# Spreading x stores and weight pieces over head pairs, a last-tile copy on VectorE, and finer waits in the last group

**Profile.** One profiled execution on the slowest core, in us unless ns is written; L12 is line 12 of the kernel. 1 busy time (PEld: TensorE's weight loads), 2 busy tenths in 40 slices (PEclk: granted clock), 3 DMA queues, 4 the chain that ended last, 5 costly groups with the idle time before them and its releaser, 6 DMA issues.

```text
span 890.5 us, 16588 instructions
## 1 busy us (share of the span) xinstructions
PE 846.0 (95%) x4964; PEld 770.3 (87%) x4965; DVE 423.0 (48%) x929; ACT 351.6 (39%) x678; POOL 263.9 (30%) x269
## 2 busy tenths in 40 slices
PE   4999999998659999999999999899999999999997
PEld 3999999998548888888888888699999999999995
DVE  5777777776895826538874000145131312213120
ACT  4666667675654433344343443233211212122111
POOL 3433333543235545545655433301010100000000
PEclk9999999998859999999999999899999999999999
DMA  6656557882555636346665110423010100000001
GB/s 163 207 127 152 128 129 202 229 216 70 158 180 174 198 108 213 108 151 202 195 204 187 37 47 24 121 82 107 35 37 35 36 16 21 1 36 1 36 1 36
DMA packets 53126, 98.16 MB, mean 110 GB/s; under 512 B 23704, under 2 KB 27160, under 8 KB 53088
## 3 DMA queue, kind: packets, MB, share of 16 engines
q1 hardware_dynamic: 46048, 79.83, 30.8%
q0 software_dynamic: 3440, 11.27, 4.3%
q10 hardware_dynamic: 3600, 6.56, 2.0%
HBM read 79.67 MB, written 17.97 MB: 110 GB/s over the span
## 4 chain that ended last, share of the span: by engine, by line
PE 94%; DVE 2%; DMA 2%; ACT 1%; issue 1%; SPq 0%; ACTq 0%; DVEq 0%
PE m_psH L1404 16%; PE m_psY L1404 16%; PE o_psU L1652 9%; PE o_psU L1653 9%; PE o_psU L1654 9%; PE psO L868 7%; PE psT L846 5%; PE psS L823 3%; PE o_psD L1652 3%; PE o_psD L1653 3%; PE o_psD L1654 3%; PE psO L863 2%; PE psS L824 2%; PE m_psT L1431 2%; PE psT L878 2%; PE m_psX L1394 1%
## 5 line engine op out<-in xcount | busy, mean ns | idle before, releaser
L1404 PE MATMUL m_psH<-wexp,m_x_high 128*128 x400 | 103.9, 403 | 1.0 <-ACT m_x_high L1341 1.0
L720 ACT ACTIVATE prob<-negs,rowmin 128x128 f32<-128x128 f32 (+2 forms) x144 | 83.4, 580 | 39.7 <-DVE rowmin L548 22.3
L1404 PE MATMUL m_psY<-wexp,m_h_high 128*128 x400 | 97.9, 397 | 1.2 <-ACT m_h_high L1352 1.2
L1652 PE MATMUL o_psU<-x_high,wb_high 128*128 128x384 f32 x288 | 97.6, 339 | 0.0
L952 DVE TENSOR_TENSOR wexp<-raw,wexp 128x1024 fp32r<-128x1024 f32 x60 | 96.3, 1610 | 1.9
L1654 PE MATMUL o_psU<-x_high,wb_low 128*128 128x384 f32 x288 | 96.3, 334 | 0.0
L1653 PE MATMUL o_psU<-x_low,wb_high 128*128 128x384 f32 x288 | 96.2, 334 | 0.0
L1300 POOL TENSOR_TENSOR m_h_low<-hT,m_h_high 128x512 fp32r<-128x512 f32 x48 | 74.7, 1577 | 72.1 <-ACT hT L1353 72.1
L1404 PEld LDWEIGHTS m_psH<-wexp,m_x_high 128*128 128x128 f32 x400 | 74.6, 192 | 16.7 <-issue 1.6
L1404 PEld LDWEIGHTS m_psY<-wexp,m_h_high 128*128 128x128 f32 x400 | 73.4, 188 | 16.1 <-issue 1.4
L1243 DVE CAST wexp<-raw 128x1024 fp32r<-128x1024 f32 x56 | 51.6, 921 | 71.5 <-PE m_psY L1404 71.4
(11 more groups left out here) (192 smaller groups left out, 1796.0 us busy)
## 6 DMA issues: line engine op xcount, KB each, us to landing
raw<-in_w SPq DMA_DIRECT2D x64, 512.0 KB, 4.9
qk_raw<-in_qk SPq DMA_DIRECT2D x64, 288.0 KB, 4.3
ys_dram<-y ACTq DMA_DIRECT2D x25, 256.0 KB, 2.0
vT_sb<-in_vT SPq DMA_DIRECT2D x16, 288.0 KB, 3.8
raw<-in_wf SPq DMA_DIRECT2D x6, 768.0 KB, 4.5
v_sb<-in_v SPq DMA_DIRECT2D x32, 128.0 KB, 2.5
out_rows_dram<-out_rows SPq DMA_DIRECT2D x16, 256.0 KB, 2.0
x_dram<-xall SPq DMA_DIRECT2D x3, 768.0 KB, 5.6
```

The costliest lines, as they stand in the source:

```text
L720: nc.scalar.activation(prob[b][:, 0:keys_of[b]], negs[b][:, :], ACT.Exp, bias=rowmin[b][:, :], scale=-1.0).then_inc(exp_done, 1)
L1404: return nc.tensor.matmul(out, rows[:, c, :], cols, start=start, stop=stop)
L1652: nc.tensor.matmul(out, ah, bh, start=(c == 0), stop=False)
```

**Old kernel.**

- time, median of 3 (all): 890.19 us (886.77, 890.19, 890.87)
- profiled execution: its time, its span: 892.33 us, 890.5 us
- PE busy: 846.0 us (95%)
- DVE, ACT, POOL busy: 48%, 39%, 30%
- granted TensorE clock, mean: 0.977
- chain that ended last: PE 94%; DVE 2%; DMA 2%; ACT 1%; issue 1%
- one `o_psD` product in the chain, 880 to 886 us: 0.23 us
- PE waits for `kl<-cum_dram`: 13.9 us in two, 11.9 us of it before the first pair

**Computes.**

```python
def reference(q, k, v, f, moe..., moe2...):
    # attention: batch 4, 8 heads, 576 positions, head size 64; causal, with a decay from f
    cum = np.cumsum(np.log(np.clip(f, 1e-4, 1.0)), axis=-1)
    scores = scale * (q @ k.T) + cum[:, None] - cum[None, :]        # masked above the diagonal
    x = softmax(scores) @ v                                         # -> x: 2304 rows of 512
    # first expert layer: each row goes to one of 8 experts
    e, gate = argmax / softmax weight of normalized(x) @ normalized(emb).T / tau
    y = gate * (np.maximum(x @ w1[e], 0) @ w2[e])                   # 512 -> 1024 -> 512
    # second layer, the same weights for all rows
    h = np.maximum(np.maximum(y @ v1, y @ v2), y @ v3)              # 512 -> 768
    return h @ w_out                                                # 768 -> 512
```

**Change tried.** Three edits. The three half-width stores of x at pair n = 4 become two at n = 4 and one at n = 5, and the first expert's piece 3 is loaded at n = 3 together with piece 2, where it was at n = 4. The last tile's copy of `psY` goes from ScalarE to VectorE, and its store from ScalarE's queue to SyncE's. In the last group, the first tile's second products wait for each low part in turn, where they waited for all six.

```diff
-                if n == 4:
-                    sp.wait_ge(x_done, NP + 2 * n)
-                    for m in range(3):
+                if n in (4, 5):
+                    sp.wait_ge(x_done, NP + 8)
+                    for m in range(2 * (n - 4), min(2 * (n - 4) + 2, 3)):
                         store_blocks(sp, BS + 3 * m, BS + 3 * m + 3, 0, DM // 2)
...
-                if 1 <= n <= d.QW:
-                    load_expert(sp, d, 0, 0, n - 1)
+                for q in {1: (0,), 2: (1,), 3: (2, 3)}.get(n, ()):
+                    load_expert(sp, d, 0, 0, q)
...
             for i in range(2):
                 load_output_piece(sp, d, i)
+            sp.wait_ge(y_copied, NT)
+            sp.wait_ge(y_stored, 16 * (NT - 1))
+            sp.dma_start(d.ys_dram[(NT - 1) * P:NT * P, :], y[:, (NT - 1) % 2, :]).then_inc(y_stored, 16)
...
+            dve.wait_ge(down_done, NT + 1)
+            dve.wait_ge(y_copied, NT - 1)
+            dve.wait_ge(y_stored, (NT - 2) * 16)
+            nc.vector.tensor_copy(y[:, (NT - 1) % 2, :], psY[:, :]).then_inc(y_copied, 1)
...
             h_copy(NT - 1)
-            y_copy(NT - 1)
...
-            def products(out, pairs):
+            def products(out, pairs, ready=None):
 
                 for c, (ah, al, bh, bl) in enumerate(pairs):
+                    if ready is not None:
+                        ready(c)
...
             def down(g, p):
-                count(pe, h_lo, g * K2 + K2)
+                last = isinstance(g, int) and g == NG - 1
+                if not last:
+                    count(pe, h_lo, g * K2 + K2)
...
-                               wo_l[:, f * DM:(f + 1) * DM]) for f in range(K2)]).then_inc(down_done, 1)
+                               wo_l[:, f * DM:(f + 1) * DM]) for f in range(K2)],
+                             (lambda f: count(pe, h_lo, g * K2 + f + 1)) if last and i == 0 else None
+                             ).then_inc(down_done, 1)
```

**After the run.** Faster: a run takes 0.76% less time than it did.

| | before | after |
|---|---|---|
| median | 889.22 us (886.77 to 891.75, 7 runs) | 883.02 us (879.61 to 885.80, 7 runs) |
| ratio | 1 | 0.9924, 95% interval 0.9899 to 0.9950 |
| profiled execution: time, span | 892.33, 890.5 us | 884.62, 882.9 us |
| mean granted clock | 0.977 | 0.985 |

The kernel is 6.2 us faster by the medians, 6.8 us by the ratio. Executions of the changed kernel lie up to 6.2 us apart, and that turns out to matter.

The account below looks back on a forecast made before the run. TensorE, busy 95% of the span, was taken to bound the kernel, so only its stops and the slower clock behind them could be won. Gains of 4.7 + 0.7 + 3.5 = 8.9 us gave 881.3 us, range 878.5 to 885.3.

Parts of the forecast that it names:

- The end: Last group of the output layer: fifteen products cover the 1.9 us wait and the clock holds, gain about 3.5 us.
- The late pairs of heads: Pair 12: without one store and the weight piece, cum's load no longer makes TensorE wait 2.01 us; gain about 4.7 us.
- The byte count: Pairs 11 and 12: 0.9 MB leaves pair 12; pair 11 then carries less than pairs 9 and 10 did without a stall.
- The check that went with the count: Pair 12: 0.9 MB at roughly 200 GB/s is 4 us, more than the 2.01 us the load was late.
- the strongest objection: Pairs 11 and 12: two pieces make pair 11's cum late, pair 12 keeps its stall, 890.7 us; no separate chance given.
- The turn between the layers: Turn to the output layer: ScalarE's 0.61 us copy of y leaves the chain by moving to VectorE, gain about 0.7 us.

**Why the prediction was right, and where its steps were off.**

The main cause of the gain is that stops of TensorE got shorter or went away, and with them stretches at half clock: at the end of the output layer (3.8 us between the two profiled executions), at the turn between the layers (0.6 us and 2.5 us of half clock behind it) and, in part of the executions, in the late pairs of heads (3 to 5 us by the start of the expert layer where no stop is left, 1.0 us in the profiled one). The prediction said 881.3 us and the time is 883.02, inside the range of 878.5 to 885.3, but the sum was made of parts that came out differently, so that it came this close is in part luck.

**The end.** The step said that fifteen products that need only the first five low parts would cover the 1.9 us wait and that the slow products behind it would go, 3.5 us in all. The profiled pair gained 3.8 us there, and with this part alone the kernel took 885.03 us against 890.54, ratio 0.9947 (0.9931 to 0.9964). The mechanism was right. That the wait always costs the clock too, 1.6 us of the sum, is not: an execution with only the attention part changed had the same 1.9 us wait and a granted clock of 1.0 behind it. From the output layer's first product to the end it took 311.7 us, where an execution without the wait took 309.5 and one with the wait and the clock down 313.3. So the wait is worth 2.2 us always and 1.6 us more where the clock falls, which it did in two traces of three.

**The late pairs of heads.** The step said that the small load of cum, which TensorE needs for its scores, would no longer be late in pair 12, that the weight piece would land in pair 11 without harm, because pairs 9 and 10 carry more without a stall, and that this would give 4.7 us. The first half held: none of the five traces with two stores in pair 12 instead of three has a wait there. The second half failed in part of the executions. In the profiled execution of the changed kernel TensorE waited 1.28 us for cum and 1.35 us for v one pair earlier, was granted half its clock for 3.4 us behind that, and the pair took 17.59 us instead of 13.2. Only 1.0 us was gained by the start of the expert layer.

What makes that stop is the second 512 KB weight piece in the pair. TensorE waited for loads that stand behind the two pieces in the same queue: a 16 KB load of v, issued 2.8 us behind the second piece, took 8.54 us to land, where it took 2.4 to 2.9 us in five executions with one piece ahead of it, and 4.0 and 5.3 us in two with both pieces and no stop. With piece 3 put back to pair 12, and nothing else, the kernel took 879.82 us with all four runs between 879.69 and 881.09, ratio 0.9886 (0.9869 to 0.9902), and the expert layer began 4.2 us earlier than in the stopped execution. With ScalarE's copy put back besides, four more runs reached 881.65 us at most, while six of the changed kernel's 13 lie from 883.0 up. The runs are few and the intervals of the ratios touch (the changed kernel's is 0.9899 to 0.9950), so the 4 us rest on the traces more than on the medians.

The byte count was the wrong measure. Pairs 9 and 10 move more bytes each than pair 11, but they are a store and one piece; pair 11 has two loads of weights in a row, with v, cum, q and k behind them, and the slower of the two landed after 6.2 us (no stop), 7.3 us (no stop) and 10.1 us (stop). Why the same transfers take 6.2 or 10.1 us stays open, as does why a store and a piece are harmless; neither was tried. The check that went with the count was off too: 0.9 MB at 200 GB/s are 4.5 us and not 4, and in the 10 us ahead of the old stop the DMA engines moved 265 GB/s, which makes 3.4 us. Either is more than the 2.01 us that the load was late, and the sum doesn't use it.

The size was also read from one execution. Two more traces with three stores and a piece in pair 12 have the stop, and the pair is 3.9 and 3.3 us too long in them, where the prediction had 4.65.

The Trainium skill's "DMA: Bandwidth & Descriptors", section "Two DMAs through the same engine are not ordered", states that within one queue of one DMA engine descriptors start in order. By that the small loads start behind the pieces, and this case's trace agrees: the load of v just told, issued at 181.42, landed at 189.96, and both pieces had landed by 188.7.

**What the strongest objection was worth.** It said that two pieces in pair 11 would make its loads late and that the time would then be 890.7 us, because pair 12 would keep its stop. The first part came true in some executions, and pair 12 did lose its stop, so the price was about 4 us on those and the time never reached 890. The changed kernel's 13 times fall into seven up to 881.9 us and six from 883.0 up. If the six are the stopped ones, as the one with a trace is (884.62 us), the forecast of 881.3 us gave the time of an unstopped execution, and the measured median, 883.02 us, is at the lower edge of the stopped ones.

**The turn between the layers.** The step put 0.7 us on taking ScalarE's 0.61 us copy out of the chain. The stop is shorter by just that: TensorE's first wait for a low part of the rows went from 1.67 to 1.07 us. What it missed is the clock. In the kernel before TensorE was granted 0.50 from its first product at 574.7 to about 580 us, and 2.5 us more than the 0.6 were gained there in the profiled pair. This is not a sure gain. Of four traces with the old copy, two show the fall (one of some 5.5 us, one of 3.4) and two don't, though their waits are the same 1.67 and 1.50 us; of four traces with the new copy none shows it. With the copy alone moved the kernel took 886.40 us, ratio 0.9960 (0.9944 to 0.9975), which is more than 0.6 us. Beside a kernel without stops in the late pairs, the old turn was 1.2 us slower (0.9900 against 0.9886), with intervals that overlap, and 1.6 us of the difference between the two traces lie behind the turn, at half clock. So the term is about 0.6 us sure and 1.6 or 2.5 us more where the clock would have fallen; eight traces are too few to give the share, and that the shorter wait is what holds the clock is likely and not shown.

The Trainium skill's "TensorE: Matmul & The Clock Gate", section "What's actually happening", states that the gate follows how busy the array has been recently, and that the activity monitor's period doesn't restart with the kernel. That agrees with equal stops that cost the clock in one execution and not in another; no run here looks at the monitor itself.

**The sum.** 4.7, 0.7 and 3.5 us were forecast. In the profiled pair they were 1.0, 3.1 less 0.2 that the expert layer gave back, and 3.8 us, 7.6 in all against 8.9. Two errors of opposite sign cancelled. Measured one by one the three parts multiply to 0.9855 (0.9947, 0.9960, 0.9947), about 13 us, while the whole gave 0.9924 and, again, 0.9913. Each part's interval reaches 1.4 to 2.4 us to either side, and each part removes or leaves stops that come by chance, so the products can't be split finer than that; with piece 3 back the whole gives 0.9886, in reach of the parts.

**What to carry to other kernels.**

When work is moved from a queue's crowded stretch to the one ahead of it, check the landing times of what is queued behind it there, not the bytes alone: two loads in a row stopped a stretch that a larger store and load did not. Here the move of one store was enough to end the old stop, and moving the weight piece as well lost 4 us again in the execution whose trace has the stop, and by the times in up to six of 13. A stop of one or two microseconds on TensorE should be priced as its length, sure, plus what the half-clock stretch behind it costs, by chance: 2.2 and 1.6 us for the wait at the end here. One profile is one draw. The spread of the times and a second profile tell whether a stop is there always or sometimes.

**What the runs showed of the hardware.**

- The same stop can cost the clock or not. Waits of 1.67 and 1.50 us with 0.6 us of work between them left the granted clock at 1.00 in two traces and brought it to 0.50 for about 3.4 and 5.5 us of work in two others. A single wait of 1.9 us at the end cost the clock in two traces of three.
- The same two transfers of 512 KB, behind the same loads, had both landed 6.2, 7.3 and 10.1 us after issue in three executions.
- VectorE's copy of the 128x512 float32 tile from PSUM took 0.69 us, where ScalarE's took 0.60. It still pays, since only the one on ScalarE stood in the way of `x_high`.
